# Expert tiles 3 to 16: h turned on VectorE in 32x32 blocks and moved by 16 on-chip transfers a tile, weights fetched by ScalarE

### What is the reference?

```python
N, D, E, F = (2304, 512, 8, 1024)
logits = x @ w_gate
expert_idx = np.argmax(logits, axis=1)
...
for e in range(E):
    mask = expert_idx == e
    xe = x[mask]
    h = np.maximum(xe @ w1[e], 0.0)
    ye = h @ w2[e]
    out[mask] = gate_w[mask, None] * ye
```

### Which lines change?

Tiles 3 to 16 (14 of the 21) have no transposes of h on TensorE and no `hrow`. VectorE turns h in PSUM in 32x32 blocks into `turned`, in two instructions. A block turned this way still lies at the partitions of its tokens, so 16 transfers from on-chip memory to on-chip memory, each of 32 partitions x 1 KB (32 KB), put the blocks in place in `moved`: 12 are issued by SyncE, 4 by ScalarE. ScalarE applies ReLU and rounds from `moved`; VectorE makes the low part in 8 instructions of 128x128 where it had 2 of 128x512. `turned`, `moved` and `h2T` have one buffer each: VectorE makes the low part of tile s before it turns tile s+1, and tile s+1 is moved when the low part of tile s is made. ScalarE now also issues the weight loads, four conditional ones in each turn of the loop.

```diff
@@ -74,6 +74,13 @@
 OOB = 4096.0
 GATES = 16
 ROW = D + GATES
+
+
+Q = 32
+GROUPS = P // Q
+TURNED = KF2 * Q
+FIRST_TURNED, LAST_TURNED = HEAD + 1, LEAST - 2
+BY_ACT = 3
 
 LEAD = 6
 FOLDS = 4
@@ -264,11 +271,12 @@
         rb = Region(wrb_at)
         pick = rb.take("pick", TT, P, dt=BF16)
         eid, first = rb.take("eid", SLOTS, dt=I32), rb.take("first", SLOTS, dt=I32)
+        loads, load_id = rb.take("loads", SLOTS, dt=I32), rb.take("load_id", SLOTS, dt=I32)
         start_i = rb.take("start_i", E + 1, dt=I32)
         landed, landed_i = rb.take("landed", DEEP), rb.take("landed_i", DEEP, dt=I32)
         closing = rb.take("closing", DEEP)
         ended, eid_f = rb.take("ended", SLOTS, E), rb.take("eid_f", SLOTS)
-        is_at, any_at, empty = rb.take("is_at", SLOTS, E - 2), rb.take("any_at", SLOTS), rb.take("empty", SLOTS)
+        is_at, any_at, empty = rb.take("is_at", SLOTS, E - 1), rb.take("any_at", SLOTS), rb.take("empty", SLOTS)
         sums = [rb.take(f"sums{i}", EPAD + E) for i in range(2)]
         tiles = rb.take("tiles", E)
         xs = [rb.take(f"xs{u}", ROW) for u in range(DEEP)]
@@ -288,6 +296,9 @@
         yT_last = rb.take("yT_last", TPC, KD * P)
         over, started, start_of, tile_at = rb.take("over", E, TT), rb.take("started", TT, E), rb.take("start_of", TT), rb.take("tile_at", TT)
         in_tile = rb.take("in_tile", TT, COLS)
+        assert rb.at <= sig_at
+        rb = Region(odd_at)
+        turned, moved = rb.take("turned", GROUPS, TURNED), rb.take("moved", GROUPS, TURNED)
         assert rb.at <= sig_at
         entries_ = Region(ysb_at)
         entries = entries_.take("entries", TT, 2, COLS, dt=BF16)
@@ -340,6 +351,7 @@
         misc_read, sig_ready, ysb_ready, hi_ready = sem("misc_read"), sem("sig_ready"), sem("ysb_ready"), sem("hi_ready")
         exps_ready, xsT_hi_ready, hrow_ready = sem("exps_ready"), sem("xsT_hi_ready"), sem("hrow_ready")
         h2T_hi_ready, w1_rounded, w2_rounded = sem("h2T_hi_ready"), sem("w1_rounded"), sem("w2_rounded")
+        hidden_turned, moved_in = sem("hidden_turned"), sem("moved_in")
 
         of_half = [(slice(a * WIN, (a + 1) * WIN), slice(a * WIN, a * WIN + KEYS)) for a in range(2)]
 
@@ -371,6 +383,33 @@
             if isinstance(e, int):
                 return t[:, e % 2, i % 2, i // 2, :]
             return t[:, bass.ds(e % 2, 1), i % 2, i // 2, :].rearrange("p a f -> p (a f)")
+
+        def by_dve(s):
+
+            return not isinstance(s, int) or FIRST_TURNED <= s <= LAST_TURNED
+
+        def nth_by_pe(s):
+
+            return s if s < FIRST_TURNED else s - (LAST_TURNED - FIRST_TURNED + 1)
+
+        def by_group(t):
+
+            return t.rearrange("t (k g r) -> t g k r", g=GROUPS, r=Q)
+
+        moved_hidden = moved[:, :, 0:KF2 * Q].rearrange("p a (m i) -> p m a i", m=KF2)
+
+        def in_groups(t):
+            return t.rearrange("p k (a i) -> p k a i", a=GROUPS)
+
+        def move_group(eng, a):
+
+            for g in range(GROUPS):
+                eng.dma_start(moved[g * Q:(g + 1) * Q, a, :], turned[a * Q:(a + 1) * Q, g, :]).then_inc(moved_in, 16)
+
+        def wait_turned(eng, s):
+
+            eng.wait_ge(hidden_turned, 2 * (s - FIRST_TURNED) + 2)
+            eng.wait_ge(h2T_ready, done(2 * s))
 
         def strip_of(t, c, kind):
             return t[:, 2 * c:2 * c + 2, kind, :, :].rearrange("p h k f -> p h (k f)")
@@ -518,15 +557,10 @@
             store_rows(NCH - 1)
             sp.wait_ge(h_used, done(NCH * KF))
             load_expert(1, range(PARTS))
-            sp.wait_ge(eid_ready, 2)
-            for e in range(2, E):
-                end = sp.value_load(start_i[0:1, e - 1:e], min_val=1, max_val=SLOTS)
-                sp.wait_ge(w1_split, 2 * e)
-                sp.wait_ge(h_psum, done(2 * end))
-                load_expert(e, (0, 1))
-                sp.wait_ge(w2_split, 2 * e)
-                sp.wait_ge(o_psum, done(end))
-                load_expert(e, (2, 3))
+            for s in range(FIRST_TURNED, LAST_TURNED + 1):
+                wait_turned(sp, s)
+                for a in range(BY_ACT):
+                    move_group(sp, a)
 
 
         @blk.gpsimd
@@ -966,7 +1000,7 @@
 
             def relu_half(s, j):
                 act.wait_ge(h_psum, done(2 * s + j + 1))
-                act.wait_ge(hT_psum, done(2 * s + j - 1))
+                act.wait_ge(hT_psum, done(2 * nth_by_pe(s) + j - 1))
                 nc.scalar.activation(hrow[:, j * BANK:(j + 1) * BANK], ps[:, H_BANK + j, :],
                                      ACT.Relu).then_inc(hrow_ready, 1)
 
@@ -974,9 +1008,39 @@
                 relu_half(s, 0)
                 relu_half(s, 1)
 
+            def moved_hi(s):
+                act.wait_ge(moved_in, 16 * GROUPS * GROUPS * (s - FIRST_TURNED + 1))
+                for j in range(2):
+                    act.wait_ge((o_half, o_psum)[j], done(s))
+                    ks = slice(KD * j, KD * (j + 1))
+                    nc.scalar.activation(in_groups(h2T_hi[:, ks, :]), moved_hidden[:, ks, :, :], ACT.Relu).then_inc(h2T_hi_ready, 1)
+
+            def load_after(s, which):
+
+                is_there = act.value_load(loads[0:1, bass.ds(s, 1)], min_val=0, max_val=1)
+                e = act.value_load(load_id[0:1, bass.ds(s, 1)], min_val=0, max_val=E - 1)
+                if which == 0:
+                    act.wait_ge(h_psum, done(2 * s))
+                else:
+                    act.wait_ge(o_psum, done(s))
+                rows_, w = ((KD // 2, w1), (KF2 // 2, w2))[which]
+                for i in (2 * which, 2 * which + 1):
+                    k = slice(i % 2 * rows_, (i % 2 + 1) * rows_)
+                    part = w[bass.ds(e, 1)].rearrange("a (k p) f -> p (a k) f", p=P)[:, k, :]
+                    act.dma_start(half_of(EW_raw, i, e).rearrange("p (k f) -> p k f", k=rows_), part,
+                                  cond=is_there).then_inc(part_in[i], 16)
+
+            def round_loaded(tile, s, which):
+
+                is_first, e = tile
+                with act.If(is_first > 0):
+                    for i in (2 * which, 2 * which + 1):
+                        act.wait_ge(part_in[i], 16 * 2 + 16 * (s - HEAD))
+                        nc.scalar.activation(half_of(EW_hi, i, e), half_of(EW_raw, i, e), ACT.Copy).then_inc(rounded[i // 2], 1)
+
             def hidden_T_hi(s):
                 for j in range(2):
-                    act.wait_ge(hT_psum, done(2 * s + j + 1))
+                    act.wait_ge(hT_psum, done(2 * nth_by_pe(s) + j + 1))
                     act.wait_ge((o_half, o_psum)[j], done(s))
                     nc.scalar.activation(h2T_hi[:, KD * j:KD * (j + 1), :].rearrange("p k t -> p (k t)"),
                                          ps[:, HT_BANK + j, :], ACT.Copy).then_inc(h2T_hi_ready, 1)
@@ -985,13 +1049,6 @@
 
                 return (act.value_load(first[0:1, bass.ds(s, 1)], min_val=0, max_val=1),
                         act.value_load(eid[0:1, bass.ds(s, 1)], min_val=0, max_val=E - 1))
-
-            def round_for(tile, which):
-
-                is_first, e = tile
-                with act.If(is_first > 0):
-                    for i in (2 * which, 2 * which + 1):
-                        round_part(e, i)
 
             copy_y(NCH - 1)
             for t in range(TPC):
@@ -1008,7 +1065,7 @@
             round_part(1, 1)
             hidden_T_hi(1)
             round_part(1, 2)
-            act.wait_ge(eid_ready, 3)
+            act.wait_ge(eid_ready, 5)
             used = used_tiles(act)
             third = expert_at(3)
             rows_hi(2, 0)
@@ -1016,7 +1073,8 @@
             rows_hi(3, 1)
             relu_half(2, 1)
             round_part(1, 3)
-            round_for(third, 0)
+            load_after(HEAD, 0)
+            round_loaded(third, 3, 0)
 
             def slot_tile(s, u, left=2):
 
@@ -1024,17 +1082,33 @@
                     next_ = expert_at(s + 1)
                 if left >= 2:
                     after_next = expert_at(s + 2)
-                hidden_T_hi(s)
+                if by_dve(s):
+                    moved_hi(s)
+                else:
+                    hidden_T_hi(s)
                 if left >= 2:
-                    round_for(after_next, 0)
+                    load_after(s + 1, 0)
                 if left >= 1:
+                    load_after(s, 1)
+                if left >= 2:
+                    round_loaded(after_next, s + 2, 0)
+                if left >= 1 and not by_dve(s + 1):
                     relu(s + 1)
                 if left >= 2:
                     rows_hi(s + 2, u)
+                if left >= 2 and by_dve(s + 1):
+                    wait_turned(act, s + 1)
+                    for a in range(BY_ACT, GROUPS):
+                        move_group(act, a)
                 if left >= 1:
-                    round_for(next_, 1)
-
-            with act.Fori(1, (LEAST - 2) // 2) as pair:
+                    round_loaded(next_, s + 1, 1)
+                if left == 0:
```

(51 more changed lines are left out.)

### Where does the old version spend its time?

One profiled execution on the slowest core, in us unless ns is written; L12 is line 12 of the kernel. 1 busy time (PEld: TensorE's weight loads), 2 busy tenths in 40 slices (PEclk: granted clock), 3 DMA queues, 4 the chain that ended last, 5 costly groups with the idle time before them and its releaser, 6 DMA issues.

```text
span 808.9 us, 15012 instructions
## 1 busy us (share of the span) xinstructions
PE 798.2 (99%) x4791; PEld 719.0 (89%) x4792; DVE 492.2 (61%) x993; ACT 305.3 (38%) x667; POOL 219.0 (27%) x201
## 2 busy tenths in 40 slices
PE   9999999999999999999999999999999999999996
PEld 8998999999999999999999999988888888888885
DVE  7898645668657764867586677726225536464351
ACT  7898743121321132131213123435334634543430
POOL 5585987032005000600230000052920110111100
PEclk9999999999999999999999999999999999999999
DMA  7998960020002002000200012325353643755100
GB/s 220 312 300 282 328 250 1 1 78 1 1 1 79 0 2 79 1 1 1 79 0 1 1 42 102 111 94 208 134 181 132 247 155 130 258 208 178 56 19 22
DMA packets 42722, 86.90 MB, mean 107 GB/s; under 512 B 6494, under 2 KB 16990, under 8 KB 42144
## 3 DMA queue, kind: packets, MB, share of 16 engines
q1 hardware_dynamic: 36144, 75.41, 26.8%
q0 software_dynamic: 3360, 10.40, 3.6%
q10 hardware_dynamic: 3152, 0.26, 0.3%
HBM read 72.54 MB, written 14.30 MB: 107 GB/s over the span
## 4 chain that ended last, share of the span: by engine, by line
PE 95%; DMA 2%; issue 1%; ACT 1%; DVE 1%; SPq 0%; DVEq 0%; ACTq 0%; POOLq 0%
PE ps L1140 28%; PE ps L1142 28%; PE ps L1141 28%; PE ps L1289 2%; PE ps L1073 2%; PE ps L1108 2%; DMA vt<-vW 1%; PE ps L1207 1%; PE ps L1093 1%; PE ps L1067 1%; ACT pr L810 1%; DMA out<-osb,sidx 0%; DMA kt<-kT 0%; PE ps L1050 0%; DVE nmax L1444 0%
## 5 line engine op out<-in xcount | busy, mean ns | idle before, releaser
L1140 PE MATMUL ps<-xn_hi,GV_hi 128*128 128x384 f32 x576 | 194.2, 337 | 0.0
L1142 PE MATMUL ps<-xn_hi,GV_lo 128*128 128x384 f32 x576 | 193.4, 336 | 0.0
L1141 PE MATMUL ps<-xn_lo,GV_hi 128*128 128x384 f32 x576 | 193.0, 335 | 0.0
L1140 PEld LDWEIGHTS ps<-xn_hi,GV_hi 128*128 128x128 f32 x576 | 108.2, 188 | 3.1
L1141 PEld LDWEIGHTS ps<-xn_lo,GV_hi 128*128 128x128 f32 x576 | 108.1, 188 | 2.7
L1142 PEld LDWEIGHTS ps<-xn_hi,GV_lo 128*128 128x128 f32 x576 | 108.1, 188 | 0.0
L1564 DVE CUSTOM_DVE_ANT_0 ps<-ysb,wrb 128x512 f32<-128x512 f32 x120 | 96.5, 804 | 6.0 <-ACT ysb L875 1.0
L868 ACT ACTIVATE h_hi<-ps 128x384 fp32r<-128x384 f32 x72 | 35.4, 491 | 163.9 <-DVE ps L1534 162.2
L862 ACT ACTIVATE sig<-ps 128x384 f32<-128x384 f32 x71 | 34.9, 492 | 156.9 <-PE ps L1142 137.8
L1142 PE MATMUL ps<-Wo_hi,h_lo 128*128 128x512 f32 x216 | 85.5, 396 | 0.0
L1141 PE MATMUL ps<-Wo_lo,h_hi 128*128 128x512 f32 x216 | 85.3, 395 | 0.0
(11 more groups left out here) (185 smaller groups left out, 1408.6 us busy)
## 6 DMA issues: line engine op xcount, KB each, us to landing
EW_raw<-w SPq DMA_DIRECT2D x32, 1024.0 KB, 7.6
vt<-vW SPq DMA_DIRECT2D x16, 512.0 KB, 5.2
y_rows<-ysb SPq DMA_DIRECT2D x6, 768.0 KB, 3.9
kt<-kT SPq DMA_DIRECT2D x47, 96.0 KB, 4.5
qraw<-qT SPq DMA_DIRECT2D x15, 288.0 KB, 3.9
xraw<-xT_rows SPq DMA_DIRECT2D x5, 768.0 KB, 5.6
xT_rows<-xo SPq DMA_DIRECT2D x12, 288.0 KB, 3.4
raw_out<-w_out SPq DMA_DIRECT2D x3, 1024.0 KB, 8.2
```

The lines of the kernel that those rows point to most:

```text
L1140: nc.tensor.matmul(out, a_hi, b_hi, start=start, stop=False)
L1141: nc.tensor.matmul(out, a_hi, b_lo, start=False, stop=False)
L1142: return nc.tensor.matmul(out, a_lo, b_hi, start=False, stop=stop)
```

### What were the times without the change?

| | value |
|---|---|
| time, median of 3 (lowest to highest) | 811.05 us (810.48 to 811.13) |
| span of the profiled execution | 808.9 us |
| PE busy | 798.2 us (99%) |
| DVE busy | 492.2 us (61%) |
| ACT busy | 305.3 us (38%) |
| share of the chain that ended last: PE | 95% |
| granted TensorE clock, 600 to 750 us | 1.00 |
| mean DMA rate, 600 to 750 us | 165 to 206 GB/s |

### What was predicted before the run?

TensorE was taken to bound the kernel at 12.28 us a loop turn; 31 us lost (6 x 4 us for subtractions, about 0.5 us wait a tile) less 12 us for transposes gave 19 us slower, 830 us, range 802 to 858.

### Faster or slower?

Run time went up by 8.0%.

The changed kernel takes 875.38 us (873.82 to 876.87, 4 runs) against 811.04 us (810.48 to 811.13, 4 runs): ratio 1.080, 95% interval 1.078 to 1.082, 64 us slower. Forecast were 830 us and a range of 802 to 858.

The account below looks back on a forecast made before the run.

Parts of the forecast that it names:

- weight work in front of it: In about six turns preparing an expert's first weights, ScalarE issues, rounding and subtraction precede VectorE's turn: 6 x 4 us.
- What the change removes: Eight transposes of h on TensorE, 1.03 us busy with their overlap; 12 us over 14 tiles, all on the path.
- the length of the chain: Single-buffered turn, 12 SyncE issues, landing, ReLU with rounding, low part: 11 to 13 us a tile against about 11.4.
- the 0.5 us of wait: About 0.5 us of wait counted in each of the 14 tiles, since the chain leaves no slack in plain tiles.
- twelve issues: SyncE's issues in the chain: three transfers take 1.37 us, 0.46 each, so twelve take 5.5 us.
- The landing: Time from issue to landing in the chain: 2.5 to 4.5 us, from a 96 KB transfer that landed after 4.5 us.
- The subtraction ahead of the turn: On VectorE, in about six turns, it waits for ScalarE and puts 4 to 6 us in front; counted 6 x 4 us.
- ScalarE's part: ScalarE first rounds h, then issues four loads: issues 1.8 us, ahead of the subtraction with one rounding of 1.9.
- The contention with the weight loads: Weight loads share the DMA engines with the moved rows in most turns, and ScalarE's four transfers queue behind them.
- The way to the other side: 32-partition transfers issue in about 0.1 us, land in 2; chain some 7 us, time 800 us; faster overall 0.20.

### Why was the prediction right in direction and wrong in size?

The kernel became 64 us slower (875.4 against 811.0), where 19 us slower with a range up to 47 us was forecast. The main cause is a chain through single buffers that is longer than a turn of the loop: VectorE turns h, SyncE issues twelve small transfers, they land, ScalarE rounds, VectorE makes the low part, and only then turns the next tile. Over the 14 tiles VectorE's turns start 16.7 us apart on average and never wait for TensorE, which needs 11.4 us for a turn of the loop. Taking the transfers out of the changed kernel brings it to 807.2 us, so 68 us hang on them. The forecast was 12 us gained by the transposes, 7 us lost by the chain and 24 us by weight work in front of it; the runs give 14 gained, 41 lost and 37 lost. The direction was right for the reasons given, and two of the three terms were too small.

- What the change removes was priced rightly. 12 us were forecast for the eight transposes of 14 tiles. With no transfers, the weight loads issued by SyncE and the turn moved ahead of the subtraction, the kernel took 797.3 us, 13 to 14 us less than before.
- The step that failed is the length of the chain, and with it the 0.5 us of wait that I counted in each of 14 tiles, 7 us. It was forecast at 11 to 13 us against 11.4 available, and called "no slack". With both repairs of the weight work (loads issued by SyncE, the turn ahead of the subtraction; 838.3 us) VectorE's turns start 12.5 to 15.6 us apart, 14.1 on average, 2.7 us above 11.4. The same kernel without transfers took 797.3 us: 41 us, or 2.9 us a tile.
- The term of that sum that was mis-sized most: twelve issues were taken as 5.5 us, from transfers of the attention stage at 0.46 us each; they took 7.5 to 7.9 us, at 0.64 us from one to the next. The landing, taken as 2.5 to 4.5 us, was 1.8 to 5.4 us in the changed kernel. Weight work still stood in some rounds of the repaired chain: in one of 13.4 us the moved rows waited about 1 us for VectorE's subtraction of weights.
- The subtraction ahead of the turn was named and counted as about 4 us in six tiles, 24 us. Moving the turn ahead of it alone gave 26 us back (849.6 us). The place was right, and nearly the size.
- ScalarE's part was too small. I took four issues, 1.8 us. It spends 3.2 to 4.7 us a turn on four register loads and four conditional issues, even in turns that fetch nothing. Weight loads issued by ScalarE with everything else as before cost 23 us (833.9 us), all of it in six turns of 15.0 to 17.4 us in place of 12.3, in which the rounding of new weights comes behind them. A work of ScalarE that fits into its idle time on average (it was busy for 68 of 150 us) does not fit where it was put. Issued by SyncE instead in the changed kernel they give 28 us back (847.4 us). The two repairs overlap: 37 us together, against the 24 us that the forecast had for weight work.
- Issues, not bytes: the same bytes in 4 transfers in place of 16 gave 43 us back (832.5 us, without putting the blocks in place), though their landing took 5.8 us at the median; an eighth of the bytes in 16 transfers gave 7 us (868.0 us). The contention with the weight loads, which I counted, was never taken out alone. The landings of the changed kernel go with it: 1.8 to 2.0 us where the DMA engines were busy for less than a fifth, 4.7 us where they were busy for 0.8.
- The clock was no cause. The granted clock fell to 0.90 behind the waits, which reads like a further loss; with the waits filled by 14 useless matmuls a tile it was 0.97, and the kernel took 876.1 us, the same. VectorE's turns, from the first to the last, took 217 us without and 219 us with them, and none waited for TensorE. I had forecast a gain of 13 to 27 us for that run.
- The way to the other side that was named, issues of about 0.1 us for small transfers and a time of 800 us, is closed: an issue of 32 KB took 0.59 us, no less than the 0.46 us of one of 96 KB.

What stays open: why these transfers are issued 0.64 us apart where those from HBM were 0.46 us apart, and how much of the long landings is due to the weights. The number of partitions is not the reason for the first, nor the bytes: from on-chip to on-chip memory an issue took SyncE 0.59 to 0.60 us with 32 or 128 partitions and with 1 KB or 128 bytes each, while one of 128 partitions to HBM took 0.36 us and one of 32 partitions from HBM 0.43 us. A version with a second buffer for the turned and the moved rows, and h computed one tile further ahead, would give the chain two turns of the loop; it was not tried. The best version with transfers, four of the sixteen blocks copied by VectorE and twelve transfers shared by two queues, took 818.3 us: none of them beats the kernel before.

### What carries over to other kernels?

Before work is moved from the engine that bounds the kernel to idle ones, lay out the new chain in time order against the time between its two fixed points on the bounding engine, issues one by one and register loads included; if it goes once around a single buffer, every microsecond above the length of the loop is paid in every turn (here 2.7 us above it in the chain, 2.9 us a tile in the time). Count transfers, not bytes, when they are small. An idle share of an engine is no room for work whose place in its order lies ahead of something that others wait for.

### What did the runs show of the hardware that was not expected?

- A transfer of 32 partitions x 1 KB on SyncE took 0.59 us to issue (median of 168; 0.51 at the least) and the next began 0.64 us after it, where transfers of 128 partitions x 192 columns of f32 in the attention stage were 0.46 us apart. With 128 bytes a partition it took the same 0.59 us, with 128 partitions 0.60 us. Of 128 partitions to HBM it took 0.36 us, of 32 partitions from HBM 0.43 us.
- One register load of ScalarE's queue took 0.28 us (median of 36), so a conditional transfer with an index costs far more than its issue (0.11 us median where mostly nothing is sent).
- A write to HBM of 512 KB landed 2.7 to 10.0 us after its issue (median 6.4 of 14), and 8.4 us where the DMA engines were busy for 0.95 of that time.
- Small on-chip transfers landed in 1.8 to 2.0 us where the DMA engines' share was 0.17 to 0.19, and in 4.7 us where it was 0.80 to 0.83.
- A mean granted clock of TensorE of 0.90 over 200 us, against 0.97 with filler matmuls, cost no time (875.4 and 876.1 us), since the loop that set the pace did not wait for TensorE.
